# Second batch's attention placed in the first layer's tiles of the first two token blocks

### What does this kernel compute?

```python
# attention: 2 batches, 8 heads, 768 positions, head size 64
k_sum = k.reshape(B, H, nb, 32, D).max(axis=3)
v_sum = v.reshape(B, H, nb, 32, D).mean(axis=3)
scores = concat([where(abs(pos_i - pos_j) < 16, scale * q @ k.T, -1e9), scale * q @ k_sum.T + log(32)])
a = exp(scores - max(scores)); a = a / (sum(a) + 1e-9)
x = a @ concat([v, v_sum])            # heads side by side: 1536 tokens x 512
# first layer, 512 -> 1536 -> 512
x = (silu(x @ w_gate) * (x @ w_val)) @ w_out
# second layer, 512 -> 2048 -> 512, with P, Q polynomials in h and |h|
h = x @ w_in
out = (P(h) / (Q(h) + 1e-6)) @ w_out2
```

### What does the change do?

The second batch's twelve groups no longer follow the first batch's. The first layer now begins behind the first batch, and its first 24 tiles (two blocks of tokens) are written out one by one; tiles 6 to 17 take one group each, and earlier and later tiles take the transposes of the second batch's keys, queries and values. The scores of such a group use banks 6 and 7 of PSUM, its output the second half of bank 6. Output weights for these 24 tiles are loaded tile by tile. ScalarE loads the tables for the exponential and for SiLU in turn. The third block of the first layer and the whole second layer are as before.

```diff
         def score_banks(g):
 
-            at = 2 * (g % 2)
+            at = 2 * (g % 2) if g < NG else 6
             return psum[:, at:at + 2, 0:HP // 2 * P].rearrange("p a (j c) -> p a j c", j=HP // 2)
 
         pT_bank = psum[:, 7, :].rearrange("p (h c) -> p h c", h=HP)
 
         def o_bank_number(g):
 
-            return 5 if g % 2 and min(TWO_OUTPUTS) <= g <= max(TWO_OUTPUTS) else 6
+            if g >= NG or g % 2 == 0:
+                return 6
+            return {NG - 3: 0, NG - 1: 2}.get(g, 5 if g > 2 else 6)
 
         def o_bank(g):
...
+            at = HP * TQ if g >= NG else 0
+            return psum[:, o_bank_number(g), at:at + HP * TQ].rearrange("p (h c) -> p h c", h=HP)
...
+        TILES = 2 * FT1
+        SHIFT = NG // 2
+        assert B == 2 and NBLK == 3 and NG == 3 * SHIFT - SHIFT
+        Q_STEPS = {2: (1, 2)}
...
+        k_late = [halves("k", NTILE + t) for t in range(NTILE)]
+        q_late = [halves("q", NTILE + t) for t in range(NTILE)]
+        late_halves = {1: k_late[0], 2: k_late[1], 3: k_late[2], 4: q_late[0],
+                       5: [x for t in range(NTILE) for x in halves("v", NTILE + t)],
+                       6: q_late[1][:1], 7: q_late[1][1:], 10: q_late[2][:1], 11: q_late[2][1:]}
+
+        def late_group(n):
+            return n + SHIFT if SHIFT <= n < SHIFT + NG else None
+
+        def group_step(g):
+            return g + 1 if g < NG else NG + g - SHIFT
+
+        order = [(g, half) for g in range(-1, NG) for half in halves_at(g)]
+        order += [(NG + n, half) for n in sorted(late_halves) for half in late_halves[n]]
...
+            def load_part(i):
+                load_gate(i)
+                load_val(i)
+
+            def load_out_tile(n):
+                if n < 2:
+                    sp.wait_ge(win_ready, NG)
                 else:
-                    load_val(n // 2)
-
-
-            def by_need(free, need, what, n):
-
-                return max(free, need - (4 if what == "tile" else 3)), need, what, n
-
-            loads = [by_need(-2 if m < NAT else last_use[tiles[m - NAT]], first_use[tiles[m]], "tile", m)
-                     for m in range(len(tiles))]
-            loads += [by_need(max(g - VS + 1, -1), g + 1, "values", g) for g in range(N_G)]
-            for _, _, what, n in sorted(loads, key=lambda load: (load[0], load[1], load[2] == "tile", load[3])):
-                if what == "tile":
-                    load_tile(n)
-                else:
-                    load_values(n)
-                    if n in WEIGHTS_BEHIND:
-                        load_weights(WEIGHTS_BEHIND.index(n))
+                    sp.wait_ge(w_o_lo, n - 1)
+                sp.dma_start(tmp[:, 2, n % 2, :], out_rows[:, n % FT1, :]).then_inc(w1o_tile_in[n % 2], 16)
...
+            def normalize(g):
                 pool.wait_ge(inv_ready, g + 1)
-
                 nc.gpsimd.tensor_tensor(probs[:, g % 3], probs[:, g % 3],
                                         inv[:, g % 3, :].unsqueeze(2).to_broadcast([P, HP, KEYS]),
                                         ALU.mult).then_inc(probs_ready, 1)
-                if g + KS < N_G:
+
+            for g in range(NG):
+                normalize(g)
+                if g + KS < NG:
                     gather_keys(g + KS)
-                if 0 < g % NG < VS:
+                if 0 < g < VS:
                     spread_value_sums(g)
-
-                if N_G - 7 <= g < N_G - 3:
-                    first_low(g - (N_G - 7))
-                if g == N_G - 2:
+                if NG - 6 <= g < NG - 2:
+                    first_low(g - (NG - 6))
+                if g == NG - 2:
                     cut_low1(0, 0, 1)
...
+            cut_low1_tile(0)
+            for n in range(1, TILES):
+                g = late_group(n)
+                if g is not None:
+                    normalize(g)
+                    if 0 < g % NG < VS:
+                        spread_value_sums(g)
+                if n + 1 < TILES:
+                    cut_low1((n + 1) // FT1, (n + 1) % FT1 // 2, (n + 1) % 2)
+                cut_low1_tile(n)
+                if n == SHIFT - 2:
+                    gather_keys(NG)
+                if n == SHIFT - 1:
+                    gather_keys(NG + 1)
+                    gather_keys(NG + 2)
+                if g is not None and g + KS < N_G:
+                    gather_keys(g + KS)
...
+            def dense_tile(n):
+                g = late_group(n)
+                if g is not None:
+                    exponentials(g)
+                    nc.scalar.preload_act_table(ACT.Silu)
+                silu_gate(n // FT1, n % FT1 // 2, n % 2)
+                if n == 1:
+                    high_x(NG - 1)
+                if n + 1 < TILES:
+                    for i, (lo, _) in enumerate(W_PARTS):
+                        if (n + 1) * P == lo:
+                            act.wait_ge(w1_in[i], 32)
+                    cut_high1((n + 1) // FT1, (n + 1) % FT1 // 2, (n + 1) % 2)
+                cut_high1_tile(n)
+                for half in late_turned(n)[:1]:
+                    take_half(half)
+                if n == SHIFT - 1:
+                    copy_value_sums(NG)
+                if g is not None:
+                    high_x(g)
+                for half in late_turned(n)[1:]:
+                    take_half(half)
+                if n == FT1:
+                    y1_high(0)
+                if late_group(n + 1) is not None:
+                    nc.scalar.preload_act_table(ACT.Exp)
+
+            cut_high1_tile(0)
+            high_x(NG - 2)
+            for n in range(1, TILES):
+                dense_tile(n)
+            for part in w1o_in:
+                act.wait_ge(part, 16)
+            first_steps(NBLK - 1, NBLK - 2)
             other_steps(NBLK - 1)
...
+            for n in range(1, TILES):
+                g = late_group(n)
+                if n == 1:
+                    low_x(NG - 1)
+                if 2 <= n < 2 + NTILE:
+                    late_maxima(n - 2)
+                if g is not None:
+                    max_and_bias(g)
+                if n == FT1 + 1:
+                    y1_low(0)
+                if g is not None:
+                    invert_total(g)
+                hidden1(n // FT1, n % FT1 // 2, n % 2)
+                if n == SHIFT - 1:
+                    copy_value_sums(NG)
+                if g is not None:
+                    copy_pT(g)
+                    low_x(g)
+            hidden1(NBLK - 1, 0, 0)
+            y1_low(NBLK - 2)
+            hidden1(NBLK - 1, 0, 1)
             rest1(NBLK - 1)
...
+                if g >= NG:
+                    pe.wait_ge(xl_ready, g)
+                    pe.wait_ge(pT_copied, g)
+                    pe.wait_ge(exp_ready, HP * g)
+                elif g >= 2:
                     pe.wait_ge(exp_ready, HP * (g - 1))
+                if g == NG:
+                    for signal in bank_copied(bank_of["v", 1, 0, 0]):
+                        pe.wait_ge(*signal)
...
+            def out_part(n, ms):
+
+                b, i = divmod(n, FT1)
+                u = n % 2
+                if ms[0] == 0:
+                    pe.wait_ge(w_o_lo, n + 1)
+                    pe.wait_ge(hid_ready, n + 1)
+                    if n == 0:
+                        pe.wait_ge(xl_ready, NG)
+                    elif i == 0:
+                        pe.wait_ge(y1l_copied, b * KT)
+                for m in ms:
+                    wh = w_o[:, u, HI, m * P:(m + 1) * P]
+                    wl = w_o[:, u, LO, m * P:(m + 1) * P]
+                    mm(acc[:, m, :], wh, hid[:, u, HI], start=(i == 0), stop=False)
+                    mm(acc[:, m, :], wh, hid[:, u, LO], start=False, stop=False)
+                    last = mm(acc[:, m, :], wl, hid[:, u, HI], start=False, stop=(i == FT1 - 1))
+                if ms[-1] == KT - 1:
+                    last.then_inc(w_o_free, 1)
+
+            def late_half(n, half):
+
+                g = late_group(n)
+                if n == 1:
+                    pe.wait_ge(xl_ready, NG - 1)
+                    pe.wait_ge(pT_copied, NG)
+                if g is not None:
+                    pe.wait_ge(xl_ready, g)
+                    pe.wait_ge(exp_ready, HP * (g + 1))
+                use_half(half)
+
+            def dense_tile(n):
+                g = late_group(n)
+                if g is not None:
+                    scores(g)
+                if n == FT1:
+                    pe.wait_ge(xl_ready, 2 * TOKENS // TQ)
+                gate(n // FT1, n % FT1 // 2, n % 2)
+                if n == 1:
+                    weigh_values(NG - 1)
+                val(n // FT1, n % FT1 // 2, n % 2)
+                for half in late_turned(n)[:1]:
+                    late_half(n, half)
+                if n == SHIFT - 1:
+                    for half in late_halves[n]:
+                        use_half(half)
+                if g is not None:
+                    transpose_probs(g)
+                out_part(n - 1, (0, 1))
```

(186 more changed lines are left out.)

16 lines of the change are left out of this document (2 added, 14 removed).

### What did one profiled run look like?

The page is one execution under the profiler, slowest core; times in us unless marked ns, Lnnn a source line. Parts: engine busy times, 40 slices in busy tenths (PEclk is TensorE's granted clock), DMA queues, the critical chain, the costliest instruction groups (busy, mean ns, idle before and its releaser), DMA issues.

```text
span 635.5 us, 10290 instructions
## 1 busy us (share of the span) xinstructions
PE 623.9 (98%) x3718; PEld 510.6 (80%) x3719; DVE 384.3 (60%) x597; ACT 355.3 (56%) x723; POOL 361.7 (57%) x304
## 2 busy tenths in 40 slices
PE   7889999999999999999999999999999999999998
PEld 4777788888888888888888887888888888888886
DVE  4788642222242222242222269999889898888886
ACT  5988732222232222232222378877887777887775
POOL 4657744444444444444444356777667776677763
PEclk9999999999999999999999999999999999999999
DMA  9999896000000000000000140000010000100001
GB/s 245 214 226 217 247 393 254 1 0 0 0 1 0 0 0 0 0 0 0 0 0 0 57 175 0 3 1 0 1 67 2 1 0 2 55 13 0 2 1 66
DMA packets 56180, 35.61 MB, mean 56 GB/s; under 512 B 38224, under 2 KB 48464, under 8 KB 55632
## 3 DMA queue, kind: packets, MB, share of 16 engines
q1 hardware_dynamic: 56144, 35.13, 19.4%
HBM read 31.98 MB, written 3.15 MB: 55 GB/s over the span
## 4 chain that ended last, share of the span: by engine, by line
PE 89%; DVE 5%; DMA 2%; POOL 2%; ACT 1%; issue 1%; DVEq 0%; ACTq 0%; POOLq 0%
PE psum L1129 17%; PE psum L1130 17%; PE psum L1131 17%; PE psum L1213 6%; PE psum L1214 6%; PE psum L1215 6%; PE psum L1103 5%; PE psum L1104 5%; PE psum L1105 5%; PE psum L1091 1%; DMA arena<-in_k 1%; PE psum L1073 1%; DMA arena<-in_q 1%; PE psum L1064 1%; PE psum L1038 1%
## 5 line engine op out<-in xcount | busy, mean ns | idle before, releaser
L1129 PE MATMUL psum<-xh,w_in 128*128 128x512 f32 (+1 forms) x480 | 187.3, 390 | 0.0
L1130 PE MATMUL psum<-xl,w_in 128*128 128x512 f32 (+1 forms) x480 | 186.8, 389 | 0.0
L1131 PE MATMUL psum<-xh,w_in 128*128 128x512 f32 (+1 forms) x480 | 186.8, 389 | 0.0
L479 POOL TENSOR_TENSOR w_o<-raw,w_o 128x512 fp32r<-128x512 f32 x84 | 108.6, 1293 | 117.1 <-ACT w_o L659 84.5
L881 DVE TENSOR_TENSOR arena<-psum,arena 128x512 f32<-128x512 f32 x36 | 24.9, 691 | 191.0 <-PE psum L1131 191.0
L479 POOL TENSOR_TENSOR w_in<-raw,w_in 128x1024 fp32r<-128x1024 f32 x35 | 83.9, 2397 | 72.9 <-ACT w_in L608 72.9
L1129 PEld LDWEIGHTS psum<-xh,w_in 128*128 128x128 f32 x480 | 90.1, 188 | 19.1 <-POOL w_in L479 0.5
L1131 PEld LDWEIGHTS psum<-xh,w_in 128*128 128x128 f32 x480 | 90.1, 188 | 18.7
L1130 PEld LDWEIGHTS psum<-xl,w_in 128*128 128x128 f32 x480 | 90.1, 188 | 18.5
L659 ACT CAST w_o<-raw 128x512 fp32r (+1 forms) x36 | 22.5, 624 | 126.9 <-PE psum L1105 125.6
L556 POOL TENSOR_TENSOR arena<-arena 128x512 f32<-128x512 f32 x48 | 62.3, 1298 | 43.9 <-ACT arena L738 43.9
(11 more groups left out here) (91 smaller groups left out, 1006.6 us busy)
## 6 DMA issues: line engine op xcount, KB each, us to landing
arena<-in_v SPq DMA_DIRECT2D x24, 192.0 KB, 5.7
arena<-in_moe_w_in SPq DMA_DIRECT2D x1, 4096.0 KB, 17.2
raw<-in_moe_w_out SPq DMA_DIRECT2D x1, 3072.0 KB, 12.2
out<-raw SPq DMA_DIRECT2D x12, 256.0 KB, 2.2
arena<-in_k SPq DMA_DIRECT2D x4, 512.0 KB, 5.8
raw<-in_moe_w_out SPq DMA_DIRECT2D x4, 512.0 KB, 8.6
raw<-in_moe_w_out SPq DMA_DIRECT2D x1, 2048.0 KB, 12.8
raw<-in_q SPq DMA_DIRECT2D x3, 512.0 KB, 6.2
```

The costliest lines, as they stand in the source:

```text
L479: nc.gpsimd.tensor_tensor(dst[LO], src, dst[HI].bitcast(F32), ALU.subtract).then_inc(lo_done, 1)
L1129: mm(bank, wh, xh[:, m, tok], start=(m == 0), stop=False)
L1130: mm(bank, wh, xl[:, m, tok], start=False, stop=False)
L1131: last = mm(bank, wl, xh[:, m, tok], start=False, stop=(m == KT - 1))
```

### How long did it take before?

| | |
|---|---|
| median of three runs | 639.99 us |
| the profiled execution, its own time | 637.4 us |
| its span | 635.5 us |
| TensorE (PE) busy | 623.9 us, 98% |
| VectorE (DVE) busy | 384.3 us, 60% |
| ScalarE (ACT) busy | 355.3 us, 56% |
| GpSimd (POOL) busy | 361.7 us, 57% |
| TensorE's share of the chain that ended last | 89% |
| granted TensorE clock, mean | 0.999 |

### Did it help?

New time over old: 1.0761, so slower.

With the change the kernel takes 689.42 us (median of six runs, 684.78 to 690.82) against 640.64 us for the kernel before beside it (six runs): 48.8 us more, a ratio of 1.0761 with a 95% interval of 1.0734 to 1.0788. It is slower.

What follows compares the result with a forecast made beforehand. TensorE was taken to bound the kernel before and after. From 640.0 us, 2.6 us of idle time won, 11.2 us of copy waits and 2.5 us in tile 13 added gave 651 us, range 641 to 662 us.

Steps and rivals of the forecast that it cites:

- That TensorE is the bound, and that little was to be won: First layer and attention: TensorE bounds before and after; moving twelve groups removes no matmul and can win only 2.6 us idle.
- The wait for the copy: Twelve tiles with a group: TensorE waits 1.1 us for VectorE's copy, 0.6 us in four of them; 11.2 us in all.
- 2.0 us of other work: Tiles with a group: before needing the copy TensorE has four transposes, 0.65 us, and six matmuls, 1.35 us.
- a half of the queries: Four of the twelve tiles have one in between; TensorE's wait there is some 0.6 us, not 1.1 us.
- the 2.4 us for the hidden values: Tiles with a group: VectorE makes hidden values in 2.4 us, then copies in 0.68 us, together 3.1 us.
- The clock: TensorE's matmuls were priced at 0.226 us each; the sum gave a lowered clock no term.
- The tile with the first block's output in VectorE's queue: Tile 13: four low-part steps, 2.8 us, stand ahead of the reciprocal on VectorE; 2.5 us estimated to reach TensorE.
- The chain from scores to probabilities: Each group: ScalarE's four exponentials, 0.374 us each, and two table loads should end within the gate and value products' 5.4 us.

### Why was the prediction wrong?

The time was to be 651 us, between 641 and 662 us; it was 689.42 us. The main cause: in each of the twelve tiles TensorE comes to the weighing of the values before VectorE, which takes the hidden values first, has copied the transposed probabilities. These waits are 29.7 us, and a lowered clock, mostly behind them, costs another 16 to 17 us. They are more than twice as long as foreseen because GpSimd's cuts of the weights hold VectorE's steps ahead of the copy. With the copy put ahead of the hidden values in VectorE's program, and the low part of the group's output ahead of their last step, nothing else changed, the kernel took 641.87 us where the one before took 639.64 us.

- **That TensorE is the bound, and that little was to be won.** The prediction said that the moved groups were no stretch of waiting, and that 2.6 us of idle time could be saved at most. Right, and even the 2.6 us did not come. The kernel with VectorE reordered has no such waits left, yet is not faster than before: its idle time is 0.8 us less, its busy time 4.8 us more. That busy time is a term that the prediction put at nothing, since no matmul is added.
- **The wait for the copy.** The mechanism was right, in the place and with the cause foretold: hidden values first, then the copy, while TensorE has 2.0 us of other work. That a half of the queries shortens the wait by 0.5 us was right as well: the four tiles with one waited 2.2 us, the others 2.6 us. The size was off, 1.1 us for a tile without such a half against 2.6 us, 11.2 us against 29.7 us in sum. The step that failed is the 2.4 us for the hidden values, read from a tile of the kernel before, in which GpSimd's cut of the gate's and value's weights ends before the third step and its cut of the output weights comes later. In the changed tiles both cuts run on end during VectorE's second and third step (in one tile the first cut meets the third step), and these take 1178 and 1734 ns, where 954 and 692 ns was their mean before: 1.3 us more in each tile. Each ends a fixed time behind the cut that it meets, 0.28 us for the second step and 0.55 us for the third, so it is held until the cut ends. With both cuts held until the hidden values are made, the steps took 428 and 692 ns, the waits 8.1 us, and the kernel 650.58 us. GpSimd is held in turn, though less: its cut of the output weights takes 1.44 us in these tiles and 1.29 us with the cuts held back. VectorE's first step, which reads one operand from PSUM, keeps its 0.69 us throughout. The Trainium skill, "SBUF — State Buffer", section "Who interferes with whom", says that a VectorE instruction with two inputs in SBUF contends with a GpSimd instruction that reads SBUF. The traces agree: the third step, with two such inputs, goes from 692 to 1734 ns. The second step, a cast with one such input, is held too, from 428 to 1178 ns, which that sentence does not cover.
- **The clock.** The sum had no term for it: it priced a wait as idle time alone, and this is the second step that failed. Behind seven of the twelve waits the granted clock fell to 1.2 GHz, and matmuls came 0.43 us apart and not 0.23 us. With the waits filled by 27.1 us of matmuls that nobody reads, the clock stayed at full speed and the kernel was 15.8 us faster, at 673.67 us. About 3 us of the clock's price lay outside the twelve tiles: the profile of the changed kernel also shows the clock down behind waits of 0.5 and 1.2 us that end at 22.8 us, and behind the wait of 2.0 us that ends at 319.3 us. The Trainium skill, "TensorE: Matmul & The Clock Gate", section "HAM oscillation — how this bites in real kernels", tells of a kernel whose clock falls again at every recurring wait. Here the trace agrees in part: it fell behind the shortest of the twelve waits, 1.8 us, and not behind the longest, 2.9 us, and what decides that no run here shows.
- **The tile with the first block's output in VectorE's queue.** 2.5 us were put down for a reciprocal that comes late behind the low parts of that output. It was not late for that: VectorE had the low parts done at 200.72 and then waited 1.1 us for the exponentials, which ScalarE had begun behind the high parts of the same output. The transposes of that tile were issued at 203.32, 0.44 us after the last matmul of the value product, where 0.23 us is the steady step: 0.2 us late. ScalarE ended SiLU at 203.70, some 0.4 us after that product, so the hidden values began late too, and the tile's wait for the copy was the longest, 2.9 us. The term is thus about 0.6 us where 2.5 us were put down, and on another engine.
- **The chain from scores to probabilities.** That four exponentials and a table load would end within the gate and value products was right: in the twelve tiles the probabilities were late only in the one just told, by 0.2 us.

In sum, from the profiles: the kernel with VectorE reordered has a span of 639.5 us with 10.8 us idle and 628.7 us busy, the changed kernel 687.6 us with 42.1 and 645.5 us. The 48.1 us between them are 31.3 us of idle time and 16.8 us of the same matmuls at a lower clock. Against the kernel before the changed kernel's span grew by 52.1 us where the sum had 11.1 us. The 41 us that it missed are 16.0 us of waits (29.7 against 11.2 + 2.5), 16.8 us of clock, 4.8 us of busy time at full clock, and 3.4 us of other idle time: 2.6 us less were foreseen, 0.8 us more came, with the single wait of 2.0 us at 319.3 us in it.

### What carries over to other kernels?

When work is moved in among other work, write down for each engine the order in which it takes the merged instructions, and put what the bounding engine waits for next ahead of what it needs a tile later. Here two such moves in VectorE's order were worth about 47 us together (689.42 against 641.87 us). Read the duration of a VectorE step together with what GpSimd does at that moment, and ask whether it will do so after the change: in this kernel a step that met a GpSimd cut ended only behind it, and holding the cuts back alone took the changed kernel from 689.42 to 650.58 us. And price a recurring wait on TensorE twice, as idle time and as the clock of the matmuls behind it: filling it, even with useless work, tells the two apart.

### What did the runs show of the hardware?

In the changed kernel's twelve tiles a VectorE step with all its operands in SBUF that begins while GpSimd cuts weights ends behind the cut, by 0.28 us (the cast, 0.43 us alone) or 0.55 us (the third step, 0.69 us alone), whether 0.5 or 2.2 us of the cut were left when it began.

TensorE's clock did not fall with waits of 0.7 us in each tile (8.1 us in twelve), and did behind seven of twelve waits of 1.8 to 2.9 us (29.7 us in sum), at the same mixture of large and small matmuls. No length of wait that is safe follows from this: the clock also fell once behind waits of 0.5 and 1.2 us, early in the changed kernel.

Going from a group's small matmuls to those of 512 columns costs something each time, though nothing waits. In the kernel with VectorE reordered (timeline of TensorE):

```profile
198.52 0.60 PE L1143 MATMUL psum<-ident,arena 128*120 128x128 f32 x4
198.87 0.48 PE L1198 MATMUL psum<-hid,w_o 128*128 128x512 f32 x1
199.19 0.39 PE L1199 MATMUL psum<-hid,w_o 128*128 128x512 f32 x1
199.42 0.40 PE L1200 MATMUL psum<-hid,w_o 128*128 128x512 f32 x1
```

The second matmul of 512 columns behind the transposes is issued 0.32 us after the first, the next one 0.23 us later. The prediction's 0.226 us was the steady step. In that kernel the busy time is 4.8 us above that of the kernel before, with as many TensorE instructions but one in the count. About 0.1 us for each of three such passages in twelve tiles would be 3.6 us of it; this is worked out, and was not tried by itself.
